# Gate logits as 16 extra columns of the attention's last product, slot tiles gathered by token, first up weights split in the last pair

**Profiler page.** One profiled execution on the slowest core, in us unless ns is written; L12 is line 12 of the kernel. 1 busy time (PEld: TensorE's weight loads), 2 busy tenths in 40 slices (PEclk: granted clock), 3 DMA queues, 4 the chain that ended last, 5 costly groups with the idle time before them and its releaser, 6 DMA issues. The chain is left out here.

```text
span 1466.3 us, 25004 instructions
## 1 busy us (share of the span) xinstructions
PE 1369.8 (93%) x7733; PEld 1210.0 (83%) x7734; DVE 873.2 (60%) x1690; ACT 638.2 (44%) x1549; POOL 345.1 (24%) x241
## 2 busy tenths in 40 slices
PE   3999999999999998837978999998999999999998
PEld 2788888888888887636866888878999999999997
DVE  2899999999999998563443444445532323223232
ACT  2788888888888887522034002004411111111111
POOL 2222222222222220389179205022101010100000
PEclk9999999999999999958998999999999999999999
DMA  7566666666666753356166313114400000000000
GB/s 165 125 140 139 139 139 147 148 150 151 150 150 150 200 141 119 125 198 246 63 209 242 107 43 111 41 55 146 143 29 15 30 15 29 14 0 21 0 22 22
DMA packets 128074, 156.85 MB, mean 107 GB/s; under 512 B 47648, under 2 KB 86816, under 8 KB 125984
## 3 DMA queue, kind: packets, MB, share of 16 engines
q1 hardware_dynamic: 112112, 114.35, 30.9%
q10 hardware_dynamic: 12880, 31.99, 6.4%
q0 software_dynamic: 3040, 9.96, 2.0%
HBM read 87.33 MB, written 29.10 MB: 79 GB/s over the span
## 5 line engine op out<-in xcount | busy, mean ns | idle before, releaser
L524 ACT ACTIVATE p_hi<-ps_t 128x512 fp32r<-128x512 f32 (+1 forms) x336 | 194.6, 585 | 71.2 <-PE ps_t L691 68.7
L657 DVE TENSOR_TENSOR p_lo<-ps_t,p_hi 128x512 fp32r<-128x512 f32 (+1 forms) x336 | 217.4, 667 | 13.6 <-ACT p_hi L524 9.3
L691 PE MATMUL ps_t<-ident,probs 128*128 128x128 f32 x1296 | 194.8, 273 | 0.7 <-DVE p_lo L657 0.4
L1009 POOL TENSOR_TENSOR w_parts<-raw_w,w_parts 128x1024 fp32r<-128x1024 f32 x64 | 150.7, 2386 | 185.0 <-ACT w_parts L1079 184.9
L691 PEld LDWEIGHTS ps_t<-ident,probs 128*128 128x128 f32 x1296 | 160.1, 140 | 25.7 <-DVE p_lo L657 1.9
L540 ACT ACTIVATE probs<-ps_s_late,neg_max 128x384 f32<-128x384 f32 x288 | 165.0, 578 | 34.5 <-DVE neg_max L591 33.4
L1625 ACT ACTIVATE silu<-ps_g 128x384 f32<-128x384 f32 x72 | 35.4, 491 | 315.8 <-PE ps_g L1731 315.8
L790 PE MATMUL ps_s_late<-kq_t 128*128 128x384 f32 x640 | 158.0, 358 | 8.4 <-ACT probs L540 7.5
L1678 DVE TENSOR_TENSOR silu<-ps_g,silu 128x384 f32<-128x384 f32 x72 | 40.1, 557 | 211.0 <-ACT silu L1625 211.0
L1079 ACT ACTIVATE w_parts<-raw_w 128x1024 fp32r<-128x1024 f32 x64 | 67.0, 1058 | 219.9 <-PE ps_h L1406 109.0
L758 PE MATMUL ps_o<-p_hi,v_hl 128*128 128x512 f32 x288 | 137.4, 477 | 1.9 <-DVE o_sb L598 1.2
(11 more groups left out here) (191 smaller groups left out, 2990.2 us busy)
## 6 DMA issues: line engine op xcount, KB each, us to landing
raw_w<-in_moe_w ACTq DMA_DIRECT2D x61, 512.0 KB, 3.4
kq_t<-kept_rows SPq DMA_DIRECT2D x32, 608.0 KB, 6.2
kq_t<-kept_rows SPq DMA_DIRECT2D x32, 320.0 KB, 7.2
raw_k<-in_k SPq DMA_DIRECT2D x32, 288.0 KB, 5.7
raw_v<-in_v SPq DMA_DIRECT2D x16, 576.0 KB, 5.3
kq_t<-kept_rows SPq DMA_DIRECT2D x32, 288.0 KB, 7.0
raw_q<-in_q SPq DMA_DIRECT2D x32, 256.0 KB, 4.1
y_by_slot<-x_out SPq DMA_DIRECT2D x25, 256.0 KB, 2.0
```

The costliest lines, as they stand in the source:

```text
L524: nc.scalar.activation(p_hi[prob_ring(kind, m)][:, 0:w], T[ring(kind, j)][:, 0:w], ACT.Copy).then_inc(hi_ready, 1)
L657: nc.vector.tensor_tensor(p_lo[n][:, 0:w], t[:, 0:w], p_hi[n][:, 0:w].bitcast(F32), ALU.subtract).then_inc(t_free, 1)
L691: last = nc.tensor.transpose(dst[:, n * P:(n + 1) * P], src, ident[:, :])
L1009: nc.gpsimd.tensor_tensor(w_part(n, parity, 1, at, PIECE), raw[j % RAW][:, :], w_part(n, parity, 0, at, PIECE).bitcast(F32), ALU.subtract) ...
```

**Timings so far.**

| | before |
|---|---|
| median of 3 runs | 1465.2 us |
| profiled execution | 1468.12 us, span 1466.3 us |
| TensorE busy | 1369.8 us (93%) |
| VectorE / ScalarE / GpSimd busy | 873.2 / 638.2 / 345.1 us |
| attention, routing, experts, last stage (from the timeline) | 0 to 599, 599 to 652, 652 to about 1020, to the end |
| GpSimd, one weight residue of 128x1024 (page) | 64 of them, 2386 ns each |
| granted TensorE clock, 620 to 650 and 650 to 680 us | 0.63 and 0.69 of full |
| data moved by DMA | 156.85 MB |

**Reference program.**

```python
# 1. attention, q k v: (4, 8, 1152, 64)
q_pool = q.reshape(B, H, S // 2, 2, D).mean(axis=3)
scores = scale * q_pool @ k.T;  attn = softmax(scores)
x = (attn @ v) -> rows (B * S/2, H * D) = (2304, 512)
# 2. experts, one of 8 for each row
logits = x @ w_gate;  e = argmax(logits);  gate = softmax(logits)[e]
eom = sigmoid(x @ w_output_gate)
y = gate * eom[e] * (relu(x @ w1[e]) @ w2[e])     # w1 512x1024, w2 1024x512
# 3. out = (silu(y @ w_gate2) * (y @ w_val)) @ w_out      # 512 -> 1536 -> 512
```

**Modification.** The x unit multiplies by `gate_rows`, a 64 column identity with the two gates' 16 weight columns beside it, so each pair also gives its share of the 16 logits of every token (row of 80 columns); GpSimd adds the shares up over the four pairs of a batch. The remainder (c) products take 128 moving columns per head, weights v, and go through the x unit as a ninth tile. Tiles of tokens are numbered in halves of 64 rows. The second program starts at the routing; the inverse table (token of each slot) is made for all 25 tiles, and all are gathered from x. The rows that zeroed `x_by_slot` go. Expert 0's w1 is split by GpSimd alone during the last pair.

```diff
 fill, "x" (TensorE)
-                        pe.wait_ge(o_free, 3 * p - 1)
-                            last = nc.tensor.matmul(t[:, at:at + D], o_sb[:, tile * P:(tile + 1) * P],
-                                                    stack2[:, :], start=True, stop=True)
+                        pe.wait_ge(o_free, 3 * p - 1 + i)
+                            if n < 2 * QT:
+                                last = nc.tensor.matmul(t[:, at:at + ROW], o_sb[:, tile * P:(tile + 1) * P],
+                                                        gate_rows[:, bass.ds(g_at + n % 2 * ROW, ROW)],
+                                                        start=True, stop=True)
+                                continue
+                            for h in range(2):
+                                last = nc.tensor.matmul(t[:, at:at + ROW], o_rest[:, h * P:(h + 1) * P],
+                                                        gate_rows[:, bass.ds(g_at + h * (GW - ROW), ROW)],
+                                                        start=(h == 0), stop=(h == 1))
 products, "c" (TensorE)
-                            for n, part in enumerate(parts_of):
-                                last = nc.tensor.matmul(dst, part[:, cc * P:(cc + 1) * P], v[:, 3 * i + cc],
-                                                        start=(i + cc + n == 0), stop=(i == 2 and cc == 2 and n == 1))
+                            both = p_hl[n][:, :].rearrange("p (s c h q) -> p s c h q", s=2, c=4, h=2)[:, :, cc]
+                            for h in range(2):
+                                c = h * CH + 3 * i + cc
+                                last = nc.tensor.matmul(
+                                    O[:, h * P:(h + 1) * P].rearrange("p (s q) -> p s q", s=2),
+                                    v_hl[v_par][:, c * P:(c + 1) * P], both[:, :, h], start=(i + cc + h == 0),
+                                    stop=(i == 2 and cc == 2), skip_group_check=True)
 outputs, "c" (VectorE)
-                        for h in range(2):   # tensor_scalar into c_half, then scalar_tensor_tensor into x_out
-                            ...
+                        nc.vector.tensor_reduce(
+                            o_rest[:, :].rearrange("p (a q) -> p a q", q=REM)[:, 0::3, :],
+                            O[:, 0:2 * P].rearrange("p (h s q) -> p h q s", h=2, s=2), AX, ALU.add).then_inc(o_free, 1)
 attention, GpSimd
+                def sum_gates(p, par, kind, at):
+                    pool.wait_ge(t_free, upto(p, kind, every, LAST_X))
+                    pool.wait_ge(gate_summed, 2 * p - 1)
+                    nc.gpsimd.tensor_tensor(settled[:, :], zeros[:, 0:1], zeros[:, 0:1], ALU.add)
...
+                    nc.gpsimd.tensor_tensor(acc, acc, main, ALU.add).then_inc(gate_summed, 1)
+                    nc.gpsimd.tensor_tensor(acc_rest, acc_rest, rest, ALU.add).then_inc(gate_summed, 1)
...
+                for j in range(RAW):
+                    pool.wait_ge(shared.early_loaded[j], 16)
...
+                    nc.gpsimd.tensor_tensor(hi, shared.early_raw[j], z, ALU.add).then_inc(shared.w_hi_done, 1)
+                    pool.wait_ge(shared.w_hi_done, j + 1)
+                    nc.gpsimd.tensor_tensor(lo, shared.early_raw[j][:, :], hi.bitcast(F32), ALU.subtract
+                                            ).then_inc(shared.w_ready[0], 1)
 routing, TensorE: x_turn, gate_logits and logits_by_token go
+                pe.wait_ge(shared.folded, 1)
+                for n in range(2):
+                    last = nc.tensor.matmul(HB[1][:, 0:4 * E]..., shared.fold[:, (1 - n) * 64:(1 - n) * 64 + P],
+                        shared.rest_sums[:, :]..., start=(n == 0), stop=(n == 1))
 routing, GpSimd
-                residues(0, 0)
+                residues(0, 0, range(W1P, PIECES))
                 residues(1, 1, range(W1P))
-                pool.wait_ge(slots_ready, 1)
-                for t in range(NT):
...
-                    nc.gpsimd.indirect_dma_start(
-                        out=xs_dram, out_offset=bass.IndirectOffsetOnAxis(ap=slot_i[:, t:t + 1], axis=0),
-                        in_=x_tiles[t], in_offset=None).then_inc(scattered, 16)
+                pool.wait_ge(tokens_ready, 1)
+                for i in range(FIRST):
+                    gather(gx[i], i, gathered_x[i])
+                for i in range(KEPT):
+                    gather(shared.kept[:, i * D:(i + 1) * D], FIRST + i, kept_gathered)
+                for i in range(LATE):
+                    gather(xs_late[:, i * D:(i + 1) * D], TILES - LATE + i, last_gathered)
                 residues(1, 1, range(W1P, PIECES))
+                pool.wait_ge(last_saved, 16)
+                for i in range(LATE):
+                    gather(xs_late[:, i * D:(i + 1) * D], FIRST + KEPT + i, late_gathered)
 routing, VectorE: one-hot of the slot's tile, 4 -> 25 tiles wide
-                    iota_t[:, 0:4].rearrange("p (o n) -> p o n", o=1).broadcast_to([P, NT, 4]), ALU.is_equal))
+                    iota_t[:, :].rearrange("p (o n) -> p o n", o=1).broadcast_to([P, NT, TILES]), ALU.is_equal))
```

More of the change, by code:

```diff
@@ L20 @@
 RAW = 4
+ROW = 80
+GW = 224
 class Shared:
@@ L32, in sb, with sem @@
             return ctx.enter_context(nc.sbuf_tensor(name, shape, dt))
+        def sem(name):
+            return ctx.enter_context(nc.semaphore(name))
         self.ident = ident
[L35 to L39, removed]
+        self.kept = kept
         self.ones = sb("ones", [P, P], BF16)
@@ L46, in __init__, with over, attention @@
         self.iota_t = sb("iota_t", [P, slot_tiles])
[L47 to L62, removed]
+        self.early_loaded = [sem(f"early_loaded{i}") for i in range(RAW)]
+        self.w_hi_done = sem("w_hi_done")
+        self.w_ready = [sem(f"w{n}_ready") for n in (1, 2)]
+        self.w_at, self.w_sb = [], []
+        for n in (1, 2):
+            self.w_at.append((nc.sbuf_base + 31) // 32 * 32)
+            self.w_sb.append(sb(f"w{n}_parts", [P, 4 * DC * 1024], F32R))
+        early = 3 * DC * 1024 - 640
+        self.early_raw = [self.over(nc, f"early_raw{i}", PIECE, F32, 1, early + i * PIECE) for i in range(RAW)]
+        self.x_out = sb("x_out1", [P, 9 * ROW])
+        self.x_stored = [sem(f"x_stored{i}") for i in range(2)]
+        self.fold = sb("fold", [P, 3 * 64])
+        self.rest_sums = sb("rest_sums", [P, 4 * 2 * experts])
+        self.logits = sb("logits", [P, NT * 2 * experts])
+        self.folded = sem("folded")
+    def over(self, nc, name, cols, dt, n, at):
+        return nc.alloc_sbuf_tensor_at(name, [P, cols], dt, offset=self.w_at[n] + 4 * at)
+def attention(nc, q, k, v, w_gate, w_out_gate, w1, w2, x_dram, ys_dram, shared):
     B, H, SK, D = k.shape
@@ L345, in _ @@
                 next_pair(0, 0, "first")
-                sp.wait_ge(zeros_ready, 1)
[L348 to L353, removed]
+                for r in range(2):
+                    for h in range(2):
+                        for n, w in enumerate((w_gate, w_out_gate)):
+                            sp.dma_start(
+                                gate_rows[r * D:r * D + D, :].rearrange("p (g c) -> p g c", c=GW)[
+                                    :, :, 9 * 2 * E * h + n * E:9 * 2 * E * h + n * E + E],
+                                w.rearrange("(g h d) e -> h d g e", h=2, d=D)[h]).then_inc(gates_loaded, 16)
+                sp.wait_ge(zeros_ready, 1)
+                tokens = x_dram.shape[0]
+                ys_rest = ys_dram[tokens:, :].rearrange("(p r) d -> p (r d)", p=P).rearrange("p (c d) -> p c d", d=P)
+                n = ys_rest.shape[1] // 2
+                rows = zeros[:, :].rearrange("p (o d) -> p o d", o=1).broadcast_to([P, n, P])
                 for i in range(2):
-                    sp.dma_start(xs_tiles[:, 0:1, i * 256:i * 256 + 256], rows[:, :, 0:256]).then_inc(x_stored[i], 16)
+                    sp.dma_start(ys_rest[:, i * n:(i + 1) * n, :], rows).then_inc(x_stored[i], 16)
                 with sp.Fori(1, LAST - 3, 2) as p:
@@ L369, in _ @@
                 next_pair(LAST - 1, 0, "mid", load=False)
[L371 to L379, removed]
+                for j in range(RAW):
+                    sp.dma_start(shared.early_raw[j][:, :], w1[0].rearrange("(c p) f -> c p f", p=P)[j]
+                                 ).then_inc(shared.early_loaded[j], 16)
                 store(LAST - 2, 1, "mid")
@@ L383, in _ @@
                     sp.wait_ge(kq_copied[h], 16 * COPIES * PAIRS)
[L384 to L389, removed]
-                store(LAST - 1, 0, "last")
+                store(LAST - 1, 0, "last")
+                for j in range(RAW):
+                    sp.wait_ge(shared.w_ready[0], j + 1)
+                    sp.dma_start(shared.early_raw[j][:, :].rearrange("p (c d) -> p c d", d=512),
+                                 w2[0].rearrange("(g c p) d -> g p c d", p=P, g=RAW)[j]
+                                 ).then_inc(shared.early_loaded[j], 16)
                 store(LAST, 1, "tail")
@@ L449, in _, with body @@
```

(182 more changed lines are left out.)

283 lines of the change are left out of this document (126 added, 157 removed).

**After the run.** The kernel needs nearly the same time, 0.26% less.

| | before | after |
|---|---|---|
| median | 1468.26 us (20 runs) | 1464.2 us (20 runs, 1461.91 to 1467.49) |
| ratio | | 0.9974, 95% interval 0.9966 to 0.9982 |
| profiled execution | 1468.12 us, span 1466.3 us | 1463.9 us, span 1462.1 us |
| TensorE / VectorE busy | 1369.8 / 873.2 us | 1355.9 / 862.8 us |
| data moved by DMA | 156.85 MB | 144.91 MB |

The kernel is 0.26% faster: 4 us where 14 were forecast. The medians here come from later runs than the 1465.2 us that the forecast started from, so the ratio is what counts.

A forecast was written before the change was run, and what follows sets the result against it. Two stretches were taken to decide: the serial routing and the attention pairs, where TensorE is busy 99.3 of 100 us. Routing gains about 20 us, attention costs 6: 1465.2 - 20 + 6 = 1451 us, range 1435 to 1474.

The forecast's parts named there:

- Gain of the removed stage: Between attention's last rows and the first routing operation: reloading x, turning it and making logits go; net 23.5 us earlier.
- 2 us for the blocked chain: Routing chain on VectorE: charged 2 us more because it now runs while GpSimd makes eight 2.4 us residues.
- Wider tables: Routing chain: stays serial but widens from 4 slot tiles to all 25, about 1.5 us by the sizes.
- Attention, forecast 6 us: Attention pairs: work added to TensorE is paid sixteen times, net 0.3 to 0.4 us a pair, 6 us in all.
- 0.43 and 0.27 us more for TensorE and 0.5 less: Each attention pair: sixteen 80-column products add 0.43 us, the rest tile's two 0.27; VectorE saves about 0.5.
- The pitch of the 128-column products: Attention's 18 remainder products, cut from 256 columns: pitch stays 0.12 us, taken as set by the weight load.
- the rival: Attention's narrow fp32r products run at quarter rate: 1.7 us more a pair, 27 in all; slower by over 0.2%: 0.22.
- the better case: Attention's remainder products: if their pitch halves instead, the kernel ends near 1438 us; no separate chance given.
- The experts and the last stage only shift.: After routing: the experts and the last stage move in time only, with no gain or cost of their own.

**Why the prediction missed.**

The forecast was 1451 us, a gain of 14; measured was a gain of 4 (ratio 0.9974). The main cause of the measured outcome is a pair of waits that stand in series on the path and eat most of what the removed logits stage gives. One is new: TensorE waits near 59 us for eight tiny loads of gate weights. Issuing them first, and nothing else, made the changed kernel 14.9 us faster (1464.2 to 1449.3). The other is VectorE blocked by GpSimd in the routing chain, the small operations from the first maximum of the logits to the table of tokens. Leaving out the eight weight residues that GpSimd makes beside it made the kernel 11.8 us faster (1452.4); about half of that blocking stood in the kernel before already. With both edits the kernel took 1439.1 us.

The forecast range, 1435 to 1474 us, held the result by luck: its width came from the pitch of the attention's products, which did not move, and neither wait was in it.

- **Gain of the removed stage, forecast 23.5 us.** Nearly right: from attention's last rows to the first maximum 28.7 us before and 3.6 us after, a gain of 25.0.
- **The step that failed first: nothing was charged for the gate weights.** The forecast priced the new columns in each pair but not the arrival of their data. SyncE issues its loads in order, and the eight for `gate_rows` stand behind the third pair's, at 63.9 to 69.1 us; each is 8 KB and lands about 2.5 us after its issue. TensorE's program waits for them once, at the end of the first pair's work, where it stood at 59 us. The wait is 12.1 us. It took both places to make it: with the loads first in the queue it is gone, and the first x unit, the product that turns a pair's output back and the only one that reads these weights, then starts only at 80.9 us, so by that estimate a wait placed there would have found the loads landed (not run). The clock makes the wait dearer: in the 5 us behind it the granted clock was 0.57, mostly the lower level of 1.2 GHz, against 1.00 in the run without the wait; ahead of it lay 13 us in which TensorE was busy for 0.9. The Trainium skill (TensorE: Matmul & The Clock Gate, Part 1) says that the throttled state is the default and activity releases it; this trace agrees, by those clocks.
- **The step that failed second: 2 us for the blocked chain, where the runs show 14.6 in all and about 7 more than before.** In the kernel before, four operations between 628.2 and 636.8 us were long, 8.1 us together where 1.1 is their length unblocked. After, seven were, and one more slightly: the chain now runs while GpSimd has eight residues of 2.3 us to make. As the times fit, each of VectorE's small operations waits for the residue under way, finishes in 0.17 us, and comes too late for the next slot. Size has nothing to do with it: 128x8 elements took 2.27 us beside GpSimd and 0.17 us without. Reduces (0.30 us) and operations with an input in PSUM (0.31 us) were not held. So the price is one residue for each operation that can be held, as long as residues are in the queue; the forecast read one long operation out of the four and priced one more. The Trainium skill (SBUF — State Buffer, Who interferes with whom) says that VectorE and GpSimd share a port pair as an exclusive lock, which copies, casts and `tensor_scalar` can take and operations with two SBUF inputs contend for, and reduces never. Every one of the long operations is of those kinds, so the trace agrees.
- **Wider tables, forecast 1.5 us.** Right: 1.2 us.
- **Attention, forecast 6 us for the sixteen pairs of heads.** Too high: with the gate loads moved, attention ends 2.8 us later than before. The middle pairs' stores lie 34.85 us apart after and 34.59 before, 0.26 us a pair where 0.3 to 0.4 were forecast, and that is close by luck. The forecast's own terms, 0.43 and 0.27 us more for TensorE and 0.5 less for VectorE, do not give 0.3 to 0.4. The sixteen products with 80 columns cost no more than with 64 (1.01 us for eight against 1.00), where 0.43 us was forecast. The ninth tile has four products and not two, so at their pitch it costs an estimated 0.45 us and not 0.27.
- **The pitch of the 128-column products, taken as unchanged at 0.12 us.** Right; both the rival (four times slower, near 1473 us) and the better case (half) fell. The better case was also summed wrongly: 18 products and 0.06 us saved on each are 17 us over sixteen pairs, so 1434 us and not 1438. That the load of the stationary operand sets this pitch is not shown: no run changed it. The Trainium skill (TensorE: Matmul & The Clock Gate, LDWEIGHTS) gives the loading of a stationary operand as its columns over 1.2 GHz, from which 128 columns come to an estimated 107 ns. The pitches of 0.11 us at 64 and 80 columns and 0.12 us at 128 are near that, but the trace records each of these loads as 0.19 us, overlapping the next, so only the pitch fits.
- **"The experts and the last stage only shift."** Missed both ways. The first expert tile comes out 9.4 us earlier counted from the token table: a gap of VectorE went with the new order of its work, and tiles no longer go through DRAM. In the kernel before, the order alone closes the gap but brings nothing (ratio 1.0004), since the third tile then waits 3.3 us behind the scatters. Against it, each of 25 tiles takes 12.5 us and not 12.3, about 5 us, of which shorter waits hide some; two runs with padding (1463.6 and 1464.8 us) rule out the operands' offset within 64 bytes. The cause is open. So is what held VectorE in the old gap. The last 1.9 us are in the third program, which ends with five stores in place of three; no run tested that.

**What to carry to other kernels.**

When a change makes an early step need a new input, find two places before pricing it: that of its load in the issuing queue, and that of the wait in the program of the engine that needs it. Eight loads of 8 KB cost 15 us here, issued late and waited for 22 us before their use. When a serial chain of small operations moves next to GpSimd work, count the operations that can be held, and charge each with one whole GpSimd instruction for as long as that work is queued. A stage that is removed shows its gain only as far as the next queue: add up the path event by event.

**What the runs showed of the hardware.**

- f32 products of 64 and of 80 columns have the same pitch (0.11 us), fp32r products of 128 and of 256 columns nearly so (0.12 us).
- One VectorE operation after the other can lose to back-to-back GpSimd instructions of 2.3 us: five in a row did, with under 0.05 us between them.
- 512-column products of the experts had a pitch of 0.233 us in the changed kernel and 0.228 us in the one before, at a granted clock of 1.00 in both between 800 and 900 us. A tile took 12.5 us in all five kernels built from the changed one, whatever the 64-byte offset of its operands, and 12.3 us in the one built from the kernel before.
